# One row-maximum instruction for both tiles of an attention unit, and four pieces of side work moved

**Profiler page.** The page is one execution under the profiler, slowest core; times in us unless marked ns, Lnnn a source line. Parts: engine busy times, 40 slices in busy tenths (PEclk is TensorE's granted clock), DMA queues, the critical chain, the costliest instruction groups (busy, mean ns, idle before and its releaser), DMA issues.

```text
span 1041.4 us, 19756 instructions
## 1 busy us (share of the span) xinstructions
PE 1019.4 (98%) x6893; PEld 915.5 (88%) x6894; DVE 529.5 (51%) x1009; ACT 469.9 (45%) x844; POOL 322.2 (31%) x367
## 2 busy tenths in 40 slices
PE   8998999998999999999999999999999999999998
PEld 7987999898887878888888999999999999999997
DVE  7777787888767735555344453223223223223222
ACT  7877787887776625544434332212212212212212
POOL 7998787977623212212111000100100100100101
PEclk9999999999999999999999999999999999999999
DMA  5435335423324646655342330100100100100000
GB/s 198 145 124 173 126 103 178 169 75 115 126 70 158 246 149 211 211 201 193 104 178 77 108 111 1 61 1 1 61 2 0 60 0 0 60 0 1 31 1 31
DMA packets 39004, 100.48 MB, mean 96 GB/s; under 512 B 3272, under 2 KB 5960, under 8 KB 38928
## 3 DMA queue, kind: packets, MB, share of 16 engines
q1 hardware_dynamic: 32864, 78.13, 21.7%
q0 software_dynamic: 5904, 21.26, 6.0%
q10 hardware_dynamic: 160, 0.08, 0.0%
HBM read 84.50 MB, written 14.95 MB: 96 GB/s over the span
## 4 chain that ended last, share of the span: by engine, by line
PE 83%; POOL 7%; DMA 3%; DVE 3%; issue 2%; ACT 1%; ACTq 1%; DVEq 0%; SPq 0%; POOLq 0%
PE hb L1552 14%; PE hp L1570 10%; PE hp L1500 9%; PE yp L1522 9%; PE gp L1552 7%; PE vp L1552 7%; PE scores L481 6%; PE xb L1570 5%; PE scores L397 5%; PE scores L515 5%; POOL qt L911 1%; POOL kt_lo L915 1%; PE hb L1515 1%; POOL k_raw L892 1%; PE scores L419 1%
## 5 line engine op out<-in xcount | busy, mean ns | idle before, releaser
L1475 POOL DMA_INDIRECT out<-stage,out_row x18 | 17.6, 978 | 398.0 <-ACT stage L1772 394.6
L692 DVE TENSOR_REDUCE neg_max<-scores 128x1 f32<-128x576 f32 x144 | 107.1, 750 | 37.9 <-PE scores L481 37.0
L708 DVE SCALAR_TENSOR_TENSOR expo<-scores,thresh,expo 128x576 f32<-128x576 f32 x144 | 112.0, 816 | 19.2 <-ACT expo L564 12.7
L564 ACT ACTIVATE expo<-scores,neg_max 128x576 f32<-128x576 f32 x144 | 104.6, 744 | 20.4 <-DVE neg_max L692 19.2
L576 ACT ACTIVATE prob_t<-scores 128x512 f32<-128x512 f32 (+1 forms) x144 | 94.0, 653 | 38.6 <-PE scores L515 19.0
L481 PE MATMUL scores<-kt_hi,qt 128*128 128x288 f32 x320 | 105.0, 344 | 0.3 <-POOL kt_lo L915 0.3
L515 PE MATMUL scores<-ident,expo 128*128 128x128 f32 x648 | 95.9, 276 | 9.5 <-DVE expo L708 9.5
L1552 PE MATMUL hb<-f_xt_hi,w_hi 128*128 128x384 f32 x288 | 97.4, 338 | 0.0
L1552 PE MATMUL hb<-f_xt_hi,w_lo 128*128 128x384 f32 x288 | 96.6, 335 | 0.0
L1552 PE MATMUL hb<-f_xt_lo,w_hi 128*128 128x384 f32 x288 | 96.5, 335 | 0.0
L481 PE MATMUL scores<-kt_lo,qt 128*128 128x288 f32 x320 | 90.9, 300 | 0.0
(11 more groups left out here) (335 smaller groups left out, 2495.2 us busy)
## 6 DMA issues: line engine op xcount, KB each, us to landing
stage<-in_moe_w SPq DMA_DIRECT2D x18, 1024.0 KB, 6.5
stage_more<-in_moe_w SPq DMA_DIRECT2D x14, 1024.0 KB, 7.8
v_in<-in_v SPq DMA_DIRECT2D x16, 640.0 KB, 3.8
q_raw<-in_q SPq DMA_DIRECT2D x30, 320.0 KB, 5.0
k_raw<-in_k SPq DMA_DIRECT2D x32, 288.0 KB, 4.4
ys<-y_out POOLq DMA_DIRECT2D x21, 256.5 KB, 3.3
stage<-in_moe_w_val SPq DMA_DIRECT2D x3, 1024.0 KB, 5.1
rows<-ys POOLq DMA_DIRECT2D x3, 769.5 KB, 4.6
```

Of the source, the lines that this page charges most:

```text
L564: nc.scalar.activation(expo[:, u % 2, SEQ * slot:SEQ * (slot + 1)], tile_scores(scores, g), ACT.Exp, bias=neg_max[:, g % 4, 0:1]).then_inc ...
L692: V.tensor_reduce(neg_max[:, g % 4, 0:1], tile_scores(scores, g), AX, ALU.max, negate=True).then_inc(s_max, 1)
L708: V.scalar_tensor_tensor(probs, tile_scores(scores, g), thresh[:, g % 4:g % 4 + 1], probs, ALU.is_ge, ALU.mult, accum_out=sums[:, p % 2, r ...
```

**Timings so far.**

| what | before |
|---|---|
| time, median of 3 | 1046.02 us (1044.74 to 1049.68) |
| the profiled execution's own time, its span | 1042.99 us, 1041.4 us |
| PE busy, share of the span | 1019.4 us, 98% |
| DVE busy | 529.5 us, 51% |
| ACT busy | 469.9 us, 45% |
| POOL busy | 322.2 us, 31% |
| chain that ended last: PE, POOL, DMA, DVE | 83%, 7%, 3%, 3% |
| DVE row maximum (line 692), 128x576 | 144 x 750 ns |
| DVE mask by threshold (line 708), 128x576 | 144 x 816 ns |
| ACT exponential (line 564), 128x576 | 144 x 744 ns |

**Computes.**

```python
scores = scale * np.matmul(q, k.transpose(0, 1, 3, 2))
thresh = np.max(scores, axis=-1, keepdims=True) - tau
scores = np.where(scores >= thresh, scores, -1000000000.0)
scores = scores - np.max(scores, axis=-1, keepdims=True)
attn = np.exp(scores)
attn = attn / (np.sum(attn, axis=-1, keepdims=True) + 1e-09)
return np.matmul(attn, v).astype(np.float32)
...
expert_idx = np.argmax(xn @ en.T / tau, axis=1)
```

**Modification.**

- Row maximum: one instruction over both tiles of a unit, after both tiles' scores, in place of one instruction per tile. Both counts of the semaphore that ACT's exponentials wait for come when it ends.
- First half's routing: the same operations, spread over more turns.
- First expert's weights: two chunks are loaded with an earlier pair, and their high parts are made one unit later.
- POOL: per pair it now splits keys and queries, then normalises the pair two before it; earlier it split both pairs of a couple and then normalised two.

```diff
-HI_AT = ((6, 9), (12, 15), (21, 24), (29, 30))
+HI_AT = ((6, 9), (13, 16), (22, 25), (30, 31))
...
+def unit_scores_ps(scores, u):
+    return scores[u % 2][:].rearrange("p (s n) -> p s n", s=2)[:, :, FIRST_AT:FIRST_AT + SEQ]
...
 def pair_of_chunk(c):
-    return (3, 5, 7, 8)[c]
+    return (3, 4, 6, 8)[c]
...
-            def max_tile(g):
-                u, slot = g // 2, g % 2
-                if slot == 1 and u >= 1:
+            def max_unit(u):
+                g = 2 * u
+                if u >= 1:
                     dve.wait_ge(s_second_scores, u)
-                else:
-                    dve.wait_ge(s_scores, u + 1)
-                V.tensor_reduce(neg_max[:, g % 4, 0:1], tile_scores(scores, g), AX, ALU.max,
-                                negate=True).then_inc(s_max, 1)
+                dve.wait_ge(s_scores, u + 1)
+                two = slice(g % 4, g % 4 + 2)
+                V.tensor_reduce(neg_max[:, two, 0:1].rearrange("p s o -> p (s o)"), unit_scores_ps(scores, u), AX, ALU.max,
+                                negate=True).then_inc(s_max, 2)
...
                 elif u == EARLY + 2:
+                elif u == EARLY + 3:
...
-                elif u == EARLY + 8:
+                elif u == EARLY + 5:
                     dve.wait_ge(s_spare, 1)
                     V.tensor_tensor(early.place[:], early.place[:], own_e, ALU.mult).then_inc(s_early, 1)
...
             for u in range(UNITS):
-                max_tile(2 * u + 1)
-                max_tile(2 * u)
+                max_unit(u)
                 thresholds(u)
                 mask_tile(2 * u + 1)
                 mask_tile(2 * u)
...
             for j in range(COUPLES):
-                for p in range(2 * j + 2, min(2 * j + 4, PAIRS)):
-                    scale_keys(p, 0)
-                    scale_keys(p, 1)
-                    split(p, 0)
-                    split(p, 1)
+                for p in range(2 * j + 2, 2 * j + 4):
+                    if p < PAIRS:
+                        scale_keys(p, 0)
+                        scale_keys(p, 1)
+                        split(p, 0)
+                        split(p, 1)
                     if p == FIRST_ROWS_AT:
                         first_rows()
-                if j == COUPLES - 1:
-                    for n in range(KC):
-                        rows_lo(n)
-                for p in range(2 * j, min(2 * j + 2, PAIRS - 1)):
-                    normalise(p)
-                    if p + 2 < PAIRS:
-                        turning_back(p + 2)
+                    if p == PAIRS:
+                        for n in range(KC):
+                            rows_lo(n)
+                    if p < PAIRS + 1:
+                        normalise(p - 2)
+                    if p < PAIRS:
+                        turning_back(p)
                 if j < CHUNKS:
                     weights_lo(j)
```

More of the change, by code:

```diff
@@ L773, in early_routing @@
                     V.tensor_reduce(consts.best[:, 0:TILES], logit[:, 0:TILES, :], AX, ALU.max).then_inc(s_early, 1)
+                elif u == EARLY + 1:
                     dve.wait_ge(s_early, 2)
@@ L776, in early_routing @@
                                     ALU.is_ge).then_inc(s_early, 1)
+                elif u == EARLY + 2:
                     dve.wait_ge(s_early, 3)
@@ L779, in early_routing @@
                                     ALU.mult).then_inc(s_early, 1)
-                elif u == EARLY + 2:
+                elif u == EARLY + 3:
                     dve.wait_ge(s_early, 4)
@@ L790, in early_routing @@
                     V.tensor_reduce(early.rank[:], early.place[:], AX, ALU.add).then_inc(s_early, 1)
+                elif u == EARLY + 6:
                     dve.wait_ge(s_early, 8)
                     V.tensor_scalar(q, early.rank[:], -63.5, 1.0 / 128, ALU.add, ALU.mult).then_inc(s_early, 1)
+                elif u == EARLY + 7:
                     dve.wait_ge(s_early, 9)
                     V.tensor_scalar(q, q, ROUND, -ROUND, ALU.add, ALU.add).then_inc(s_early, 1)
+                elif u == EARLY + 8:
                     dve.wait_ge(s_early, 10)
                     V.scalar_tensor_tensor(early.row[:], q, -128.0, early.rank[:], ALU.mult, ALU.add).then_inc(s_early, 1)
+                elif u == EARLY + 9:
                     rows_of(0, 11)
-                elif u == EARLY + 9:
+                elif u == EARLY + 10:
                     rows_of(1, 12)
@@ L803, in early_routing @@
                     V.tensor_tensor(rest, rest, pre, ALU.subtract).then_inc(s_early, 1)
+                elif u == EARLY + 12:
                     dve.wait_ge(s_early, 16)
```

**Forecast.** The prediction took attention to be bound by a 4.5 us loop a unit instead of PE's 3.73 us. Kernel before 1046 + seven couples 27 + nine units outside 6 + side work 2 = 1081 us, 8 times in 10 between 1067 and 1094.

**Effect.** The kernel now needs 3.9% more time.

The changed kernel took 1085.61 us (median of 4 runs, 1085.16 to 1087.49) against 1045.49 us (4 runs, 1044.74 to 1049.68) for the kernel before: a ratio of 1.0386, 95% interval 1.0363 to 1.0409. It is slower by 40 us.

What follows compares the result with a forecast made beforehand.

Steps and rivals of the forecast that it cites:

- DVE does not pace the units, so the saving is worth nothing by itself: In attention, the merged maximum saves DVE about 0.15 us a unit, worth nothing by itself since DVE idles for scores.
- It closes a loop of 4.5 us a unit: In attention, turning, slot-0 scores, merged maximum, exponential and mask follow in a loop: 4.5 us a unit against 3.73.
- PE's part up to the start of the maximum: In the attention loop, turning, turn back and slot-0 scores until the maximum starts take 1.41 us.
- the tail unit: At each couple's tail, larger matmuls in the loop add about 1 us, so a couple takes 41.6 us.
- With the looser pace little of the side work's 14 us comes back: In attention's seven couples, POOL, ACT and DMA have room, so little of 14 us comes back, some 2 us.
- The sum: Whole kernel: 1046 + 27 + 6 + 2 = 1081 us, later stages staying as they are.
- The 27 us for seven couples: In attention, seven couples of 41.6 us take 291 us, 27 more than the 264.1 of before.
- The other terms: Nine attention units outside the seven couples add 0.75 us each, 6 to 7; side work enters with 2 us.
- The other side: In attention, PE's queued work covers the 0.75 us, pace stays 3.73 us: 1033 us; faster by over 0.5% given 0.05.

**Why the prediction was right.**

**The main cause.** Attention goes in units of two tiles, slot 0 and slot 1; nine units are a couple. One maximum instruction over both tiles can start only when both tiles' scores are there, and both exponentials then wait for all of it. PE makes the slot-0 scores of a unit only after it has turned slot 1 of the preceding one, so turning, scores, maximum, exponential and mask follow each other in a ring, once a unit. In the changed kernel that ring takes 4.62 us a unit, read from the chain, where PE alone needs 3.73, as the kernel before shows. With one maximum per tile put back and all else of the change kept, the kernel took 1031.2 us, 1.2% less than before; with the merged maximum it took 1085.6. With two separate instructions under the merged one's waits it took 1088.6 us. So the waits cost the time, not the width of the instruction.

**"DVE does not pace the units, so the saving is worth nothing by itself": not tested alone, and the saving was mis-sized.** It fits the kernel before, where DVE waited 37.0 us for scores, but no run merges the maxima without joining their waits. Once the maximum stands in the ring its length does count a little: with two instructions under the merged one's waits a unit took 4.65 us, not 4.62, and the kernel 1088.6 us, not 1085.6 (the intervals of the two ratios to before overlap). The saving was put at 0.15 us a unit, from the durations of a small and a large reduction. Two maxima in a row take 1.43 us from the start of the first to the end of the second, the merged one 1.37. The saving is 0.06 us. Durations of neighbours on DVE overlap in the trace (0.75 us each, 1.43 for the pair), and their sum overstates the pair. The page "Perfetto Trace Analysis" of the Trainium skill, section "Optimizing Scalar/DVE Operations", says that grouping operations can help if the engine is saturated, and that where it is not saturated but causes bubbles on other engines, breaking instructions up may let work finish sooner. This case agrees with the second half, as long as breaking up also frees the waits: DVE was busy 51% of the span, and separate maxima, each with its own wait, beat the merged one by 5%, while two instructions under joint waits gained nothing (1088.6 us). The first half is not tested here, since no run had DVE saturated (at most 52% of the span).

**"It closes a loop of 4.5 us a unit": right in kind, 0.11 us short.** The maximum (1.37 us, put at 1.36) and the exponential (0.75, put at 0.74) measured as estimated; the mask with its sum took 0.84 on the chain, 0.06 less than its 0.90. The term that was too small is PE's part up to the start of the maximum, put at 1.41 us from a stretch where PE ran without stopping. In the loop it is 173.51 - 171.94 = 1.57 us. Two pieces of the 0.16 are seen: the turning of slot 1 takes 0.66 us after a stop, against 0.60 in the flow, and the maximum starts 0.12 us after the scores on the chain. It now has two semaphores to wait for, and one of them appears there as an item of DVE's queue of 0.05 us; that the second wait is the reason was not tested by itself. A couple came to 42.73 us instead of 41.6, the tail unit adding 1.15 (42.73 - 9 x 4.62) where 1 was put, and over seven couples that is 7.9 us. A couple grew by 7.1 us (from 35.64 with separate maxima) and not by nine times 0.89: of the tail unit's extra work on PE, 1.15 us show in the ring and 2.1 when PE paces.

**"With the looser pace little of the side work's 14 us comes back": right in number, and the pace is the larger part of the reason.** Over seven couples the kernel before lost about 14 us to waits for side work (POOL's splits, a gather, DVE's routing). 2 us were forecast to be left, and 1.9 were. This is where the expected gain of the other three parts went: they do win 12.6 us when PE paces (1031.2 against 1043.8 us), but in the changed kernel a chain that is 0.9 us longer a unit would have hidden much of those losses anyway. With the merged maximum alone, and the side work in its old place, the seven couples took 353.72 - 48.57 = 305.15 us, 6 above seven clean ones. So of the 14 us some 8 vanish in the slack without being moved, and some 4 of the other 6 went because the work was moved.

**The sum.** 1046 + 27 + 6 + 2 = 1081 us was forecast, 1085.6 measured, inside the range of 1067 to 1094. The 27 us for seven couples should have been 35 (7 x 42.73 - 264.1). The other terms held: 1.9 us of side work for 2, and some 6 us outside the seven couples (43.0 later at the end of attention, less the 36.9 of the couples). So in the traces the sum was some 7 us short. In the medians it is 5 short, only because the traced execution of the kernel before happened to be 2.5 us below its median. The later stages stayed as they were, as assumed: from the first expert matmul to the end they took 729.5 us before and 728.7 after.

**The other side, "PE's queued work covers the longer chain, 1033 us": it fell.** PE stopped for the mask 64 times in the 72 units, 45.5 us in all. Its value of 1033 is almost what the kernel takes with one maximum per tile put back (1031.2 us), so the price was right and the condition was not met.

**What to carry to other kernels.**

Before two instructions are merged, look at what each one waits for and who waits for each: the merged one starts with the later input and releases with the later output. If an engine's work for the next round depends on the result of this one, add up the whole ring of waits and compare it with the busiest engine's work per round. With separate maxima PE's work set the pace here (3.73 us a round); with joined waits the ring did (3.90 and 4.62 us), and most of the excess was paid in every one of the 72 rounds. And time a pair of neighbours from first start to last end, not by adding two durations.

**What the runs showed of the hardware that was not expected.**

A stop of PE of a few microseconds can cost more than its length. With the merged maximum alone, the dense routing on DVE held PE for 3.79 us. A piece of that routing on the chain of that kernel:

```profile
270.01 1.28 DVE e_row L800
```

Its timeline, 274.5 to 281.3 us, PE:

```profile
274.89 1.12 PE L519 MATMUL scores<-ident,expo 128*128 128x128 f32 x4 [3.79 <-DVE expo L712]
...
278.45 1.99 PE L401 MATMUL scores<-prob_t,v_in 128*64 128x128 f32 x20
```

And the busy time by stretch of the same kernel (start:end, length, busy time and instructions of each engine, granted clock, DMA share, GB/s):

```profile
262.00:270.00 8.00, 7.33 (x77) 6.59 (x79) 5.66 (x14) 4.87 (x13) 7.68 (x9) 1.00 0.09 32
...
275.00:281.00 6.00, 6.00 (x39) 5.48 (x40) 3.92 (x9) 3.59 (x9) 0.00 (x0) 0.59 0.73 288
281.00:290.00 9.00, 8.33 (x84) 7.25 (x82) 6.46 (x16) 5.23 (x12) 5.62 (x6) 1.00 0.01 2
```

Behind the stop the granted clock averages 0.59 for 6 us, so most of that stretch lies at the lower of the two levels, 1.2 GHz. The turning of slot 1 takes 1.12 us there against 0.66 behind the usual stop. The values' 20 matmuls take 1.99 us against 1.31 at full clock (the kernel before, at 154.26 us). Of the 5.2 us that this couple lost, 3.1 are the stop itself (3.79 us against the usual 0.67); the other 2 fit the slower work behind it. The kernel before had the same after a stop of 3.08 us, where the cause was not the routing but a late chunk of the first expert's weights, for which ACT waited ahead of an exponential. Its busy time by stretch:

```profile
103.00:107.00 4.00, 3.73 (x21) 3.38 (x23) 2.55 (x8) 2.46 (x6) 1.74 (x3) 0.66 0.01 4
```

In the changed kernel PE stops far more often for the mask, 64 times, but for 0.59 to 1.64 us each time, and the granted clock stayed at 1.00. The length of one stop does not settle it: in the kernel before, a stop of 2.65 us for the dense routing (it ended at 239.31 us) left the clock at 1.00 for the 4 us behind it, and one of 2.28 us for POOL (it ended at 285.61 us) was followed by 4 us at 0.62. What decides between the two stays open here. With the merged maximum, then, spreading the routing saved the low clock as well as the wait; in the kernel before, the low clock came behind a weight load and POOL's work.
